# The low halves of the dense layer's weights computed on GpSimd instead of VectorE

## What was changed

`first_lo` moves from VectorE's program to GpSimd's, with the same operands. In VectorE's program the calls stood behind `masked(u)` and before `x_lo(u)`. In GpSimd's program the first three pieces of a unit stand ahead of `check_y(u)`, and the other three behind `pre_inv(u + 1)`.

```diff
--- before.py
+++ after.py
@@ -390,6 +390,12 @@
             pool.memset(half_b[:], 0.5).then_inc(filled, 1)
             pool.memset(inv_b[:], -1.0).then_inc(filled, 1)
 
+            def first_lo(lo, hi):
+                for i in range(lo, hi):
+                    pool.wait_ge(piece_h, i + 1)
+                    pool.tensor_tensor(dest1(i, True), raw1(i), dest1(i, False).bitcast(F32),
+                                       ALU.subtract).then_inc(piece_l, 1)
+
             def pre_inv(u):
                 pool.wait_ge(r_done, u + 1)
                 if u:
@@ -482,9 +488,13 @@
 
             pre_inv(0)
             for u in range(UNITS):
+                if u < B:
+                    first_lo(6 * u, 6 * u + 3)
                 check_y(u)
                 if u + 1 < UNITS:
                     pre_inv(u + 1)
+                if u < B:
+                    first_lo(6 * u + 3, 6 * u + 6)
 
             def expert_lo(ex, slot, lo, hi):
                 for i in range(lo, hi):
@@ -854,12 +864,6 @@
                     dve.tensor_tensor(x2l_s[:, n], accb[n][:], x2h_s[:, n].bitcast(F32), ALU.subtract)\
                        .then_inc(x2l_done, 1)
 
-            def first_lo(lo, hi):
-                for i in range(lo, hi):
-                    dve.wait_ge(piece_h, i + 1)
-                    dve.tensor_tensor(dest1(i, True), raw1(i), dest1(i, False).bitcast(F32), ALU.subtract)\
-                       .then_inc(piece_l, 1)
-
             def gate_out(c):
                 dve.wait_ge(gate_done, c + 1)
                 dve.tensor_reduce(logits[:, c * B:(c + 1) * B, :],
@@ -900,8 +904,6 @@
                 if b == 0 and c >= 2:
                     x2_lo(c - 2)
                 masked(u)
-                if not moe:
-                    first_lo(6 * u, 6 * u + 3)
                 if moe:
                     g_lo(t + 1)
                     g_max(t + 2)
@@ -920,8 +922,6 @@
                     g_max(t + 3)
                 if scans:
                     p_sum(u + 1)
-                if not moe:
-                    first_lo(6 * u + 3, 6 * u + 6)
                 x_lo(u)
                 if even and u + 3 < UNITS:
                     scale(u + 3)
```

## The computation

```python
B, H, S, D = 4, 8, 768, 48                      # attention; N = B*S = 3072 tokens, H*D = 384
# 1. linear attention with a complex decaying state
scale = min(|a|, 0.999) / (|a| + 1e-6);  a = a * scale
for t in range(S):
    S_re, S_im = a_re*S_re - a_im*S_im + outer(k[t], v[t]), a_re*S_im + a_im*S_re
    y[t] = q[t] @ S_re
x = y.transpose(0, 2, 1, 3).reshape(3072, 384)
# 2. dense layer, w_in [384, 2048], w_out [2048, 384]
h = x @ w_in
g = where(h >= 1, h, where(h <= -1, 0, (h + 1)**2 / 4))
x = g @ w_out
# 3. eight experts, w1 [8, 384, 1024], w2 [8, 1024, 384]
logits = x @ w_gate;  P = exp(logits - logits.max())
for _ in range(8):                              # Sinkhorn
    P /= P.sum(1, keepdims=True) + 1e-9
    P /= P.sum(0, keepdims=True) + 1e-9
    P *= N / E
out = sum(P[:, e:e+1] * (maximum(x @ w1[e], 0) @ w2[e]) for e in range(8))
```

## Baseline

| | |
|---|---|
| median of 3 runs | 2473.51 us |
| runs | 2469.31 to 2480.91 us |
| profiled execution | 2480.91 us, span 2479.1 us |
| TensorE matmul busy | 2332.8 us, 94% |
| VectorE busy | 1035.0 us, 42% |
| ScalarE busy | 765.1 us, 31% |
| GpSimd busy | 332.3 us, 13% |
| in the chain that ended last | PE 83%, DVE 9%, ACT 6% |

### Profiler output for the unedited kernel

One profiled execution on the slowest core, in us unless ns is written; L12 is line 12 of the kernel. 1 busy time (PEld: TensorE's weight loads), 2 busy tenths in 40 slices (PEclk: granted clock), 3 DMA queues, 4 the chain that ended last, 5 costly groups with the idle time before them and its releaser, 6 DMA issues.

```text
span 2479.1 us, 32720 instructions
## 1 busy us (share of the span) xinstructions
PE 2332.8 (94%) x12283; PEld 2072.6 (84%) x12283; DVE 1035.0 (42%) x2057; ACT 765.1 (31%) x1509; POOL 332.3 (13%) x423
## 2 busy tenths in 40 slices
PE   3679999999999999999999999999999999999999
PEld 3567777777787788998998899998998899889998
DVE  7778888878863234222222222222222222222222
ACT  3345555555544512211222221222222122222111
POOL 0000000000000212111111111111211111111100
PEclk9689999999999999999999999999999999999999
DMA  2211111111101411111111111131111011111101
GB/s 83 78 54 40 56 36 57 34 52 36 56 20 41 149 30 33 31 30 29 34 35 34 34 30 30 30 129 52 35 34 31 27 30 34 35 35 30 30 15 26
DMA packets 89321, 106.47 MB, mean 43 GB/s; under 512 B 9000, under 2 KB 76840, under 8 KB 89128
## 3 DMA queue, kind: packets, MB, share of 16 engines
q1 hardware_dynamic: 89128, 103.99, 13.7%
HBM read 89.80 MB, written 14.16 MB: 42 GB/s over the span
## 4 chain that ended last, share of the span: by engine, by line
PE 83%; DVE 9%; ACT 6%; issue 2%; DMA 0%; SPq 0%; DVEq 0%; ACTq 0%
PE bank L1112 14%; PE bank L1114 14%; PE bank L1113 14%; PE bank L1229 11%; PE bank L1231 11%; PE bank L1230 11%; PE bank L1098 2%; PE bank L1099 2%; PE bank L1093 2%; PE bank L1103 1%; ACT ubuf L567 1%; ACT ubuf L569 1%; ACT ubuf L565 1%; PE bank L1088 1%; DVE tmp L719 1%
## 5 line engine op out<-in xcount | busy, mean ns | idle before, releaser
L665 ACT ACTIVATE h_h<-bank 128x512 fp32r<-128x512 f32 x384 | 229.8, 598 | 1264.7 <-PE bank L1114 1264.7
L1229 PE MATMUL bank<-w_h,h_h 128*128 128x384 f32 x1536 | 515.1, 335 | 0.0
L1231 PE MATMUL bank<-w_h,h_l 128*128 128x384 f32 x1536 | 515.0, 335 | 0.0
L1230 PE MATMUL bank<-w_l,h_h 128*128 128x384 f32 x1536 | 514.8, 335 | 0.0
L968 DVE SCALAR_TENSOR_TENSOR h_l<-bank,h_h 128x512 fp32r<-128x512 f32 x384 | 265.2, 691 | 541.9 <-ACT h_h L665 541.4
L492 POOL TENSOR_TENSOR w_l<-stage,w_h 128x256 fp32r<-128x256 f32 x384 | 286.2, 747 | 1344.9 <-ACT w_h L646 1344.8
L1112 PE MATMUL bank<-x2h,w_h 128*128 128x512 f32 x1152 | 454.3, 394 | 6.4 <-issue 5.7
L1113 PE MATMUL bank<-x2l,w_h 128*128 128x512 f32 x1152 | 453.1, 393 | 0.0
L1114 PE MATMUL bank<-x2h,w_l 128*128 128x512 f32 x1152 | 453.1, 393 | 0.0
L981 DVE SCALAR_TENSOR_TENSOR acc<-bank,prob,acc 128x384 f32<-128x384 f32 x168 | 103.7, 617 | 573.5 <-PE bank L1231 573.5
L1229 PEld LDWEIGHTS bank<-w_h,h_h 128*128 128x128 f32 x1536 | 288.6, 188 | 1.9
(11 more groups left out here) (134 smaller groups left out, 2504.9 us busy)
## 6 DMA issues: line engine op xcount, KB each, us to landing
stage<-w_ SPq DMA_DIRECT2D x384, 128.0 KB, 2.1
qb<-q_in_ SPq DMA_DIRECT2D x24, 192.0 KB
kb<-k_in_ SPq DMA_DIRECT2D x24, 192.0 KB
vb<-v_in_ SPq DMA_DIRECT2D x24, 192.0 KB
x_hi<-x2h_s SPq DMA_DIRECT2D x18, 256.0 KB, 2.9
x_lo<-x2l_s SPq DMA_DIRECT2D x18, 256.0 KB, 3.2
x2h<-x_hi SPq DMA_DIRECT2D x6, 768.0 KB, 7.6
x2l<-x_lo SPq DMA_DIRECT2D x6, 768.0 KB, 9.1
```

Of the source, the lines that this page charges most:

```text
L665: act.activation(h_h[:, f], hc[f % 3][:], ACT.Relu).then_inc(hh_done, 1)
L1229: pe.matmul(dst, h_h[:, f, t_], w2s[slot][0][:, f], start=f == 0, stop=False)
L1230: pe.matmul(dst, h_h[:, f, t_], w2s[slot][1][:, f], start=False, stop=False)
L1231: mm = pe.matmul(dst, h_l[:, f, t_], w2s[slot][0][:, f], start=False, stop=f == NF2 - 1)
```

## On the chip

The edit cost 0.52% of the run time.

The changed kernel takes 2484.4 us (median; 2483.39 to 2495.3) where the kernel before took 2472.1 us: 1.0052 of before, interval 1.0029 to 1.0076. A second, later comparison gave 2486.38 against 2477.65 us, a ratio of 1.0030, interval 1.0013 to 1.0048. The kernel is slower, by 9 to 12 us in the medians.

A forecast was written before the change was run, and what follows sets the result against it. A chain of short VectorE, ScalarE and TensorE steps sets the pace in the first four units; the gain of some 6 us is handed back by GpSimd's order, net +1.9 us on 2473.5: 2475.5 us, range 2468 to 2483.

The forecast's parts named there:

- Where the change acts: Only the first four units, about 150 of 2473.5 us, where short VectorE, ScalarE and TensorE steps set the pace.
- The turn at the end: Last three pieces, behind pinv of unit 4, end at 152.6 us; TensorE starts the dense layer about 1.9 us later.
- a line through two other sizes: GpSimd: 256 columns take 747 ns and 768 take 1820 ns, so a piece of 512 about 1.28 us.
- The time freed before that: VectorE, units 1 to 4: 7.2 us leave the chain; 1.2, 1.6, 1.5 and 1.5 come back, 5.8 us.
- That it would be kept: The 5.8 us still stand when rr of unit 4 is ready, so its pinv begins at 146.95 instead of 152.75 us.
- The forecast's start 1.9 us later: TensorE's first dense-layer matmul, at 150.89 us before, waits for the low halves, ending at 152.6 us on GpSimd.
- GpSimd's idle time: GpSimd in the first four units: nearly idle, does the pieces more slowly, and its pinv of units 1 to 3 stays ahead.

## Review

### Why the prediction was wrong

**What was measured.** The kernel took 2484.4 us, and is slower by 0.30 to 0.52% (9 and 12 us in the medians of two comparisons); forecast was 2475.5 us, in a range of 2468 to 2483. The main cause is the place of the last three pieces. In GpSimd's program they stand behind pinv of unit 4, which waits for the last results of unit 3, and TensorE may not begin the dense layer without them: 1.80 us of pinv and 3.67 us of pieces stand between rr and the first matmul, and the way from TensorE's last attention step of unit 3 to the first dense matmul grew by 5.9 us. Moving these three pieces alone, with the other 21 left on VectorE, made the kernel 1.0049 of before; moving the other 21 alone made it 1.0005 (interval 0.9988 to 1.0022). This cause was in the forecast. What the forecast left out is that the other 21 also cost more on the chain than they freed.

**Where the change acts: right.** What the traces show of it lies in the first 160 us, and the first dense matmul is the mark: 150.89 us before, 156.49 after. The mean clock of the two is alike (0.66 and 0.63 from 60 to 120 us, 0.71 in both from 120 to 150), but what was granted in TensorE's long steps is not. The changed kernel had 1.00 in steps 10 and 11 of unit 1 and took 5.01 us for them, where the kernel before had 0.50 and took 9.49. Over units 1 to 3 this gave it 4.0 us that no operation saved on VectorE accounts for, so that the 5.6 us between the two marks would be 9.6, an estimate.

**The turn at the end: right in mechanism and in size.** The forecast had the three pieces behind pinv of unit 4, each 1.28 us by a line through two other sizes, and TensorE waiting for them. They took 3.67 us for 3.8.

**The time freed before that: right in size.** The forecast counted 5.8 us by the time that rr of unit 4 is ready. From the start of TensorE's last attention step of a unit (12, counted from 0) to its first step of the next unit, the changed kernel was faster by 1.3, 1.9 and 1.4 us behind units 0 to 2, and by 1.5 from that step of unit 3 to pinv of unit 4; 0.3 us came back in unit 2. That is 5.8 us.

**That it would be kept: wrong, and this is the step that failed.** The forecast put the cost of GpSimd's pieces to VectorE's own operations at nothing. It was 7.8 us on the chain: TensorE's way from its transposes of qt to those of kt, for which VectorE makes kt, grew from 5.17, 5.16 and 5.17 us in units 1 to 3 to 7.18, 8.14 and 7.19, and that from its step 8 to its step 10 in units 0 and 2 by 0.4 us each. While GpSimd subtracts, VectorE's operations with two operands in SBUF stand still for as long as one of GpSimd's: 1.63, 1.50 and 1.50 us in a row for 0.55, 0.56 and 0.56. Over the span VectorE's busy time fell by 4.9 us for 15.0 us of work removed. So instead of a gain of 5.8 us at rr of unit 4 there was a loss of about 2; the 1.8 us by which pinv of unit 4 did come earlier (150.98 for 152.75) are the 4.0 us of the clock less this loss. The forecast's start 1.9 us later, with these 7.8 us added, is 9.7 us later: what the profile shows without the clock's share (9.6). With memsets in place of the subtractions, and the last three ahead of pinv, the slow operations were gone, and the way from qt to kt was 5.17 us again, while the time freed stayed. The Trainium skill states this rule (SBUF — State Buffer, Who interferes with whom): a VectorE instruction with two SBUF inputs contends with a GpSimd instruction that reads SBUF, not with one that only writes it. The traces agree: 1.50 us beside a subtraction, 0.56 beside a memset. The forecast could have had it from the trace of before, where such an operation took 1.25 us beside pinv and 0.55 just after it.

**GpSimd's idle time: misread.** It was idle, but not free: its work in units 0 to 3 ran at VectorE's expense, and slower itself, 4.67 us for three pieces beside a working VectorE and 3.70 us alone.

**Putting the last three first is no cure.** With them ahead of pinv the wait was gone, but the kernel stayed at 1.0032 of before (interval 1.0018 to 1.0047). They then blocked three VectorE operations for 2.9 us, ahead of TensorE's steps, which came 2.3 us later for it.

**What stays open.** With the clock's 4.0 us taken out, the first pair of profiles shows the dense layer 9.6 us later (0.39%). A second pair, with like clocks in the long steps (23.4 us before and 23.7 after for steps 10 and 11 of units 1 to 3), shows it 11.0 us later (0.44%), at 161.83 for 150.83 us. Both lie in the intervals of the two comparisons (0.29 to 0.76% and 0.13 to 0.48%). The split between the two causes is less sure. The chain gives the order 5.9 us and the other 21 pieces some 3.5 to 4.5 us at a like clock, but the kernel with only the last three moved measured 0.30 to 0.69% (7 to 17 us) over before, and the one with only the 21 moved -0.12 to 0.22%. What sets the clock wasn't settled either. In the four profiles of variants, all of one chip, TensorE had the low level in nearly all of these long steps, also where the program is that of a kernel which had the full clock there on another. Chip, moment and program aren't told apart by this. From the first dense matmul to the end it was 2328.2 and 2323.3 us before, 2319.9 and 2329.8 us after, so no further cost is seen there, and one of a few us would not be.

### What to carry to other kernels

Before work goes to an idle engine, look in the trace of before at what the busy engine's operations cost while the idle one runs: here one row beside pinv held the answer. Work that gates another engine's next stage must not stand behind an operation that waits for the end of the present stage in an in-order program. Freed time counts only as far as it reaches the next common wait. And before a mark on the chain is compared between two profiles, the same steps of TensorE are compared for their clock: here the clock made up 4.5 us of a lead of 4.8 us.

### What the hardware showed

- Beside GpSimd's subtractions VectorE was held up, for about one of GpSimd's instructions each time, where it had two operands in SBUF: 128x96 operations of 0.26 us took 1.20 and 1.31 us beside three GpSimd pieces of 4.10 us. GpSimd was slower for it too, 4.67 us for three pieces that take 3.70 us alone. Of the operations with fewer, one with an operand in PSUM wasn't held up: kt<-bank,kb took its usual 0.54 us at 130.86 us, in the midst of three pieces from 128.06 to 132.07. But a TENSOR_SCALAR with its one operand in SBUF was: sqa<-yr took 1.31 us at 104.30 us, beside pieces from 102.06 to 106.73, and 0.36 us before the change.
- The clock granted to TensorE was not the same in two executions of one kernel: over the same two steps, in which it was busy throughout, it was 1.00 in one (5.01 us) and 0.50 in the other (9.49 us), which is 4.5 us on the chain.
- Two spans of one kernel differ by as much as the effect looked for: 2476.4 and 2491.6 us. A stage's marks could be compared where spans couldn't, once the clock in the steps between them was taken into account.
